# Moving the padding fills behind an expert's weight load, and the weight load ahead of the second row tile

## What was changed

SyncE no longer waits for tile 1 (`xg_in[1]`) before it loads the raw weights of turn 2; it loads them as soon as all scatters have landed. The fills of experts 1 to 7 all move to SyncE, behind that load; before, SyncE issued those of experts 1 to 3 and ScalarE those of 4 to 7, ahead of the wait for the scatters. The fill of expert 0 keeps its place, and so do all waits on fills.

```diff
             sp.wait_ge(s.fill_rows_ok, 1)
             fill(0, s.fill_in)
-            for e in range(1, E // 2):
-                fill(e, s.fills_in)
             for c in range(XT):
                 sp.wait_ge(s.x_out[c], 16 * B // 2)
-            sp.wait_ge(s.xg_in[1], 16)
             load_raw(2, True)
+            for e in range(1, E):
+                fill(e, s.fills_in)
             sp.wait_ge(s.placed, 3)
...
-            def fill(e):
-
-                row = act.value_load(fill_row[0:1, e:e + 1], min_val=0, max_val=(E + 1) * REG - P)
-                act.dma_start(x_sorted[bass.ds(row, P), :], zeros[:, :]).then_inc(s.fills_in, 16)
-
-            act.wait_ge(s.fill_rows_ok, 1)
-            for e in range(E // 2, E):
-                fill(e)
             for c in range(XT):
                 act.wait_ge(s.x_out[c], 16 * B // 2)
             act.wait_ge(s.fill_in, 16)
```

## The program it belongs to

```python
# attention: r, k, v are (4, 8, 768, 48)
cur = einsum('bhd,bhe->bhde', u * kt, vt)
y[:, :, t] = einsum('bhd,bhde->bhe', rt, state + cur)
state = w * state + einsum('bhd,bhe->bhde', kt, vt)
# x = y as 3072 tokens x 384
expert_idx = argmax(x @ w_gate)            # 8 experts
out[mask] = gate_w[mask] * (relu(x[mask] @ w1[e]) @ w2[e])   # F = 1024
# dense block: elu, 384 -> 2048 -> 384
out = elu(out @ w_in) @ w_out
```

## The kernel as it stood

| | |
|---|---|
| median of 3 runs | 893.84 us |
| the profiled execution's own time | 892.58 us |
| its span | 890.9 us |
| PE busy | 859.4 us (96%) |
| POOL busy | 401.1 us (45%) |
| granted clock, mean | 0.993 |
| PE L1377, up product (low x high), mean of one | 396 ns |
| PE's wait for the row tile at 183.52 us | 0.37 us |
| raw down weights, issue to landing, median | 6.9 us |
| row tile `xg`, issue to landing, median | 3.1 us |
| `w_raw` split L539, first start | 195.1 us |

### Profiler output for the unedited kernel

One profiled execution on the slowest core, in us unless ns is written; L12 is line 12 of the kernel. 1 busy time (PEld: TensorE's weight loads), 2 busy tenths in 40 slices (PEclk: granted clock), 3 DMA queues, 4 the chain that ended last, 5 costly groups with the idle time before them and its releaser, 6 DMA issues.

```text
span 890.9 us, 17035 instructions
## 1 busy us (share of the span) xinstructions
PE 859.4 (96%) x5339; PEld 780.2 (88%) x5339; DVE 408.4 (46%) x822; ACT 246.9 (28%) x513; POOL 401.1 (45%) x287
## 2 busy tenths in 40 slices
PE   6999998899999999999999999999999999999996
PEld 5988987788998998998988999999899998999995
DVE  7888886525543535444335553333333332233221
ACT  3333332122221221221223433332223232332231
POOL 7787885026753736446201333423422532423424
PEclk9999999899999999999999999999999999999999
DMA  6988993523544333255111000100100100000000
GB/s 183 240 234 248 251 264 131 180 105 126 177 155 139 116 107 137 91 185 188 42 54 54 18 19 1 54 19 1 46 27 0 44 27 0 35 0 0 36 2 36
DMA packets 48992, 83.98 MB, mean 94 GB/s; under 512 B 6816, under 2 KB 27040, under 8 KB 48544
## 3 DMA queue, kind: packets, MB, share of 16 engines
q1 hardware_dynamic: 35232, 59.80, 22.4%
q10 hardware_dynamic: 10624, 13.83, 4.7%
q0 software_dynamic: 3072, 9.46, 2.9%
HBM read 65.92 MB, written 17.15 MB: 93 GB/s over the span
## 4 chain that ended last, share of the span: by engine, by line
PE 80%; issue 11%; POOL 3%; DVE 2%; DMA 2%; SPq 1%; POOLq 0%; another core or an unknown queue 0%; ACT 0%; DVEq 0%; ACTq 0%
PE bank L1375 10%; PE bank L1377 10%; PE bank L1376 10%; PE bank L1453 5%; PE bank L1454 5%; PE bank L1455 5%; PE bank L1472 5%; PE bank L1473 5%; PE bank L1474 5%; PE bank L1400 3%; PE bank L1253 3%; PE bank L1298 2%; PE bank L1312 2%; PE bank L1287 2%; PE bank L1264 2%
## 5 line engine op out<-in xcount | busy, mean ns | idle before, releaser
L632 POOL TENSOR_TENSOR glo<-gf,ghi 128x512 fp32r<-128x512 f32 x96 | 124.0, 1292 | 303.1 <-ACT ghi L1196 303.0
L980 DVE TENSOR_SCALAR he<-he 128x512 f32<-128x512 f32 x96 | 41.0, 427 | 240.1 <-ACT he L1214 240.0
L1214 ACT ACTIVATE he<-bank 128x512 f32<-128x512 f32 x96 | 57.4, 598 | 252.6 <-PE bank L1455 252.6
L1472 PE MATMUL bank<-wout_hi,ghi 128*128 128x384 f32 x376 | 126.5, 336 | 0.3 <-issue 0.3
L1473 PE MATMUL bank<-wout_lo,ghi 128*128 128x384 f32 x376 | 126.2, 336 | 0.0
L1474 PE MATMUL bank<-wout_hi,glo 128*128 128x384 f32 x376 | 126.2, 336 | 0.0
L1453 PE MATMUL bank<-x2hi,win_hi 128*128 128x512 f32 x288 | 115.0, 399 | 0.0
L1454 PE MATMUL bank<-x2lo,win_hi 128*128 128x512 f32 x288 | 113.5, 394 | 0.0
L1455 PE MATMUL bank<-x2hi,win_lo 128*128 128x512 f32 x288 | 113.3, 393 | 0.0
L1375 PE MATMUL bank<-w_sb,hThi 128*128 x248 | 85.7, 346 | 2.5 <-issue 2.5
L1377 PE MATMUL bank<-w_sb,hTlo 128*128 x248 | 83.2, 335 | 0.0
(11 more groups left out here) (183 smaller groups left out, 1510.9 us busy)
## 6 DMA issues: line engine op xcount, KB each, us to landing
w_raw_up<-w SPq DMA_DIRECT2D x12, 768.0 KB, 6.0
w_raw_down<-w SPq DMA_DIRECT2D x12, 768.0 KB, 6.9
w_raw<-w SPq DMA_DIRECT2D x24, 256.0 KB
xg<-x_sorted ACTq DMA_DIRECT2D x31, 193.0 KB, 3.1
y_rows<-ye ACTq DMA_DIRECT2D x31, 192.5 KB, 2.6
k_in<-kT SPq DMA_DIRECT2D x48, 96.0 KB, 3.0
r_in<-rT SPq DMA_DIRECT2D x48, 96.0 KB, 3.1
kn_in<-kn SPq DMA_DIRECT2D x24, 192.0 KB
```

Source lines behind the costliest of these rows:

```text
L632: pool.tensor_tensor(glo[f % GS][:, :], gf[f % 2][:, :], ghi[f % GS][:, :].bitcast(F32), ALU.subtract).then_inc(s.g_lo, 1)
L1214: act.activation(he[f % 2][:, :], bank[1 + f % 2][:, :], ACT.Exp).then_inc(s.exp_done, 1)
L1472: pe.matmul(to, ghi[f % GS][:, rows], wout_hi[:, f, :], start=(f == 0), stop=False)
```

## Expected

It took TensorE, fed by row tiles through DRAM, to bound the seam. Tile 1's delay of 4.9 us, less 0.4 given back, plus 1 for the lower clock made 5.5 us more: 899.3 us, range 896.0 to 902.5.

## Timing with the edit

The edit cost 0.56% of the run time.

The changed kernel took 898.93 us (median of 6 runs, 897.53 to 899.07) where the kernel before took 893.88 us (6 runs, 892.25 to 895.99): 5.05 us more, ratio 1.0056, 95% interval 1.0042 to 1.0070. On a second chip, with three more rounds, it was 898.93 against 892.47 us, ratio 1.0087 (1.0063 to 1.0110).

What follows compares the result with a forecast made beforehand.

Steps and rivals of the forecast that it cites:

- what the change would do: At the seam: weights not urgent until 195 us, fills still gate tile 1's read, its up product moves by about 4.9 us.
- the pace of the issues: On SyncE's queue: four weight issues from about 164.8 to 166.9 us, then seven fills 1.3 us apart, ending near 175.7.
- The rival: Seven fills go out 0.5 us apart; tile 1 lands near 178.5, time 896 us; within 0.5% was given 0.33.
- the landing of the fills: Before tile 1's read: fills issued until near 175.7 us land near 178.3, tile 1 about 2.7 us later, near 181.
- what was given back: TensorE's wait for the slow read of the tile asked for at 177.38 goes away: 0.37 us, counted as 0.4.
- the lower clock: After TensorE's longer idle time some products run slower, 0.63 us where the average is 0.396; counted as 1 us lost.
- the slip of tile 0: Tile 0 shares the DMA engines with the weights; a slip of 3 us there disappears in the wait for tile 1.

## Review

### Why the prediction was right, and where its terms were not

**The main cause.** TensorE waits for row tile 1, 7.4 and 8.8 us in two profiles of the changed kernel and not at all before. The tile may be read only when all fills of padding rows have landed, and the change puts seven of them on one queue, behind the scatters' end and behind 3 MB of weights. With the fills left early and only the weights moved ahead, there was no wait for tile 1, and the kernel took 2.2 us more than before (ratio 1.0023). With the fills late but no weights ahead of them, the wait was 4.1 us and the cost 3.5 us (1.0036). Both together cost 5.05 us (1.0056) on one chip and 6.5 us (1.0087) on another.

**Right: what the change would do.** It was forecast that nobody needed the weights sooner, that the fills still gate the read of tile 1, and that the up product of tile 1 would therefore move. The forecast was 5.5 us more, 899.3 us; measured were 5.05 us more, 898.93 us. The forecast gave a chance of 0.61 to a loss of over 0.5%; the ratio of 1.0056 is just beyond that, and its interval, from 1.0042, reaches to both sides.

**Right: the pace of the issues.** Seven fills at 1.3 us each were to be out 10.9 us after the weights began. They were out after 10.8 us in one profile (160.70 to 171.53) and 11.2 us in the other. The rival, in which they follow at 0.5 us like the weights, didn't come about: one queue alone kept the pace that two had had. Between two fills the queue's engine reads the next row number into a register (0.27 us, and 0.15 us of register arithmetic behind it), which the weights with their fixed addresses don't need.

**Mis-sized: the landing of the fills.** It was taken as 2.6 us, as for a transfer that meets nothing. It was 5.52 and 4.93 us, because 3.1 MB of weights were to be moved before the fills: the engines moved about 300 to 410 GB/s from 162.9 to 175.2 us without a gap. With no weights ahead, the last fill landed in 2.02 us; with half of them ahead, in 3.97 us. Tile 1 was to be there 16 us after tile 0 was asked for, and was there after 19.7 us, 3.5 us later than forecast. Of these, 2.9 us are the landing of the last fill, and 1.0 us is a step that the forecast had at nothing: from that landing to the request for tile 1, in which ScalarE reads the row number. The forecast also took tile 1 of the kernel before as asked for right behind tile 0; it was 4.05 us behind it, which changes no term.

The Trainium skill, "DMA: Bandwidth & Descriptors", section "Queues, rings and completion order", says that each DMA engine consumes the descriptors of one queue in order and takes turns between queues packet by packet. By that rule the fills, on the weights' own queue, wait for the weights, and tile 0, on ScalarE's queue, only shares with them. The traces fit it: tile 0 was transposed 4.5 us after its request, far short of the 9.4 us in which the second part of the weights landed. They don't isolate it: no run has the fills behind the weights' issue but on another queue. What is shown is the part of the bytes ahead, not that of the shared queue.

**Mis-sized the other way: what was given back.** Two terms made up for most of it. The scatters landed 1.9 us sooner once only one fill, and not eight, ran beside them: 2.8 to 2.9 us from the last issue in the two profiles of the changed kernel, 4.7 us before, 4.7 and 4.8 us with early fills and only the weights' release moved; the forecast had reckoned with 0.7 us. And the slow read of tile 2, no longer beside the weights, gave back 2.1 us in the traces instead of 0.37. The 0.37 us were only the wait that the profile charges to the transfer. From the last up product of tile 1 to the first down product of tile 0 it had been 2.55 us (the wait, the transposes, and 1.24 us of "issue" that nothing hid) and became 0.48 us. The 2.1 us rest on one trace of the kernel before. With early fills and the weights released by tile 0 that gap was gone as well, at the price of 1.9 us of waiting for tile 1, and the trace was 2.5 us shorter there, while the medians fell by only 0.6 us; how much of the 2.1 us an ordinary execution gives back is open.

By the traces, then, an error of 3.5 us met three of 1.2, 1.7 and 0.8 us (the last for the lower clock, below) the other way. The mechanism was right; that the total came within half a microsecond is luck.

**About right: the lower clock.** 1 us was forecast. Transposes and products of tile 1 began at the lower clock (1.2 of 2.4 GHz, granted clock 0.53 in the 5 us before 182) after TensorE had stood, 0.63 us each instead of 0.40. With unused products in the gap they ran at the full clock, and the stretch to the first down product was 1.0 to 1.25 us shorter. The time fell by only 0.5 us, which the runs can't tell from nothing. It can be more: with half of the weights ahead of the fills, tile 1 came 1.0 us sooner, and the granted clock stayed at 0.53 for the 5 us from 184 us, so that 0.8 us of it were lost again. Between the traces of before and after, only 0.2 us of it comes through (from the transposes of tile 1 to its last up product 6.67 us before, 6.84 after): before, that stretch held 0.36 us of waiting for relu and 0.73 us of issue, which are now over or hidden by the time tile 1 is there.

**Half right: the slip of tile 0.** The forecast called it harmless, since it disappears in the later wait for tile 1. In the changed kernel that holds: TensorE waits for tile 1 all the same. By itself it isn't harmless: with early fills and the weights released together with tile 0 the kernel lost 2.2 us, and with the weights released by tile 0 instead it lost nothing (891.88 against 892.47 us, ratio 0.9999). The traces of these two differ by 2.7 us at the first down product, and tile 0 is 2.3 us of it.

Still open is how large the cost is: 5.05 us on one chip and 6.5 us on the other, where their profiles have 5.3 and 5.4 us at the first down product, against the same trace of the kernel before. The other open point is the piece of 1.4 to 2.1 us at the end of the attention, which seven of eight profiles have and the first one of the changed kernel lacks.

### What to carry to other kernels

Small transfers that gate the next read belong ahead of a large load whose data nobody needs yet; issued behind it, they land only after its bytes, whatever their own size. Whether another queue would spare them that was not tested. Count also the step from a landing to the next request (here 1.0 us). A slow transfer can cost more than the wait charged to it, since what follows the wait (short transposes, and a stretch of "issue" in which the kernel reads registers) no longer hides under the work before it: measure from the last product ahead of the gap to the first behind it. A large load that is not urgent should be released by the landing of the urgent small read, not together with it; here that took the cost from 2.2 us to none.

### What the runs showed of the hardware

A row tile of 193 KB asked for together with 3 MB on another queue landed in 4.4 us in the changed kernel and 4.9 us with early fills, instead of 2.6 to 2.7; asked for 1.3 us behind the start of that load it took 6.9 us. Scatters by GpSimd landed 1.9 us later with eight fills of 193 KB in flight than with one. The last fill landed in 2.0 and 4.0 us with none and half of 3 MB ahead of it, and in 4.9 to 5.8 us with all of it. The Trainium skill, "DMA: Bandwidth & Descriptors", section "Anatomy of one DMA — SWDGE (gpsimd) path", gives for transfers issued by GpSimd a fixed cost of about 2.0 us plus the bytes at 436 GB/s, which for 193 KB would be about 2.5 us (estimate). The fills with nothing ahead, issued by SyncE, landed in 2.0 to 2.4 us.
